# Values of chunk 0 in the banks of attention, and chunk 1's run of attention at beats 12 to 22

### What does this kernel compute?

```python
# attention: 4 batches, 8 heads, 576 rows, head size 64, window 128
scores = where(mask, q @ k.T / sqrt(64) + bias, -1e9)
x = softmax(scores) @ v                      # then [4, 576, 512]
# first layer, w_in 512 x 1024, w_out 1024 x 512
h = maximum(x @ w_in, 0)
x = (h * sigmoid(conv3(h)) ) @ w_out
# second layer, w_val and w_out 512 x 512
gate = sigmoid(conv5_causal(x))
y = (gate * (x @ w_val)) @ w_out2
```

### Which lines change?

Chunk 0's values go to banks 6, 4, 5, 7 in place of 0, 1, 2, 3. Chunk 1's run of attention moves two beats later and waits for those values to be read. GpSimd makes the low half of the second panel of value weights in one go at beat 1 of chunk 1, in place of a piece in each of beats 2 to 5. ScalarE computes the gate of the last rows of chunk 0 at beat 8 of chunk 1, in place of the last beat of chunk 0.

```diff
@@ -57,6 +57,7 @@
 FIRST_SLOTS, FIRST_CLOSE = (1, 3, 5, 7), DOWN0
 EVEN_SLOTS, EVEN_CLOSE = (12, 14, 16, 18), 20
 ODD_SLOTS, ODD_CLOSE = (10, 12, 14, 16, 18, 20), 22
+SECOND_SLOTS, SECOND_CLOSE = (12, 14, 16, 18, 20, 22), 23
 
 PLAIN = 3
 
@@ -80,6 +81,7 @@
 
 UP_BANK = (4, 5, 6, 7, 0, 1, 2, 3)
 OUT_BANK = (0, 1, 2, 3)
+VAL0_BANK = (6, 4, 5, 7)
 
 
 LAST = CHUNKS - 1
@@ -265,7 +267,8 @@
             return banks[2] if step < FIRST and aside(step) else t_ps
 
         def val_bank(c, m):
-            return KM + m if c == LAST else m
+
+            return KM + m if c == LAST else VAL0_BANK[m] if c == 0 else m
 
         def out_bank(c, m):
             return {LAST - 1: m, LAST: KM + m}.get(c, OUT_BANK[m])
@@ -323,6 +326,9 @@
                 return 0, (), None
             if c % 2 == 0:
                 return (STEPS * (c // 2) + FIRST) // 2, EVEN_SLOTS, EVEN_CLOSE
+            if c == 1:
+
+                return STEPS // 2, SECOND_SLOTS, SECOND_CLOSE
             return STEPS * (c // 2 + 1) // 2, ODD_SLOTS, ODD_CLOSE
 
         def slot_at(c, j):
@@ -496,8 +502,10 @@
                 if c == 0 and j == DOWN0 + P_OUT:
                     for at in range(0, PANEL, PIECE):
                         val_low(P_VAL, at)
-                if c == 1 and 2 <= j < 2 + PANEL // PIECE:
-                    val_low(P_VAL + 1, PIECE * (j - 2))
+                if c == 1 and j == 1:
+
+                    for at in range(0, PANEL, PIECE):
+                        val_low(P_VAL + 1, at)
 
             walk(slot, close, beat)
 
@@ -646,6 +654,8 @@
                     hidden_rows(c, j)
                 if c < CHUNKS and j < KW:
                     center_rows(c, j)
+                if c == 1 and j == KW:
+                    gate2_rows(0, KM - 1)
                 if c < CHUNKS and 1 <= j < KW + 1:
                     gate_rows(c, j - 1)
                 if g is not None and j < KW:
@@ -666,7 +676,9 @@
                     out_rows(*out_of(c, j))
                 if c < CHUNKS and j >= OUT0 + 2:
                     gate2_rows(c, 2 * (j - OUT0) - KM)
-                    gate2_rows(c, 2 * (j - OUT0) - KM + 1)
+                    if c > 0 or j < BEATS - 1:
+
+                        gate2_rows(c, 2 * (j - OUT0) - KM + 1)
 
 
             act.dma_start(k_all[:, :, 0:P], k_in[0, :, :, 0:P]).then_inc(qk_loaded[0], 16)
@@ -1081,7 +1093,7 @@
 
             def val(c, m):
                 if c < LAST:
-                    pe.wait_ge(g1_done, KW * (c + 1) + UP_BANK.index(m) + 1)
+                    pe.wait_ge(g1_done, KW * (c + 1) + UP_BANK.index(val_bank(c, m)) + 1)
                 else:
                     pe.wait_ge(g1_done, KW * c + m + 1)
                 if m == 0:
@@ -1109,8 +1121,10 @@
 
             def down(c, m, part):
                 if part == 0:
-                    if c > 0:
+                    if c > 1:
                         pe.wait_ge(g2_done, KM * (c - 1) + m + 1)
+                    elif c == 1:
+                        pe.wait_ge(g1_done, KW + UP_BANK.index(m) + 1)
                     else:
                         pe.wait_ge(g1_done, KM + m + 1)
                 for k in range(KM * part, KM * part + KM):
@@ -1146,6 +1160,12 @@
                     if c > 0 and first_of_run(g):
 
                         pe.wait_ge(g1_done, KW * c + KM)
+                    if c == 1 and first_of_run(g):
+
+                        pe.wait_ge(g2_done, KM - 1)
+                    if c == 1 and first_of_run(g - 1):
+
+                        pe.wait_ge(g2_done, KM)
                     slot(g)
                 if closed is not None:
                     close(closed)
```

### What did one profiled run look like?

How to read it: one execution, slowest core, us unless ns; L and a number is a source line. 1 busy time by engine, 2 the same in 40 slices (tenths; PEclk the granted TensorE clock), 3 DMA queues, 4 the chain that set the end, 5 groups by cost and what they waited for, 6 DMA issues and landing times.

```text
span 433.2 us, 10214 instructions
## 1 busy us (share of the span) xinstructions
PE 418.6 (97%) x3680; PEld 384.8 (89%) x3680; DVE 317.1 (73%) x1109; ACT 275.7 (64%) x885; POOL 86.6 (20%) x121
## 2 busy tenths in 40 slices
PE   7879999699999999999999999999999999999997
PEld 5557689698899989998889988998889999999997
DVE  5978969768966788288994788378894778457750
ACT  3867883957668754587767854487666954276132
POOL 2142659620002300050000500032000320023000
PEclk9999999979999999999999999999999999999999
DMA  8873220002112002300223002120211000000002
GB/s 296 313 264 92 73 76 2 0 2 73 42 53 75 2 6 72 127 2 2 76 64 101 2 3 74 58 71 2 75 50 67 2 2 2 28 29 2 0 17 94
DMA packets 24274, 25.84 MB, mean 60 GB/s; under 512 B 6048, under 2 KB 18336, under 8 KB 24224
## 3 DMA queue, kind: packets, MB, share of 16 engines
q1 hardware_dynamic: 23696, 24.93, 17.8%
q10 hardware_dynamic: 528, 0.26, 0.2%
HBM read 20.47 MB, written 4.72 MB: 58 GB/s over the span
## 4 chain that ended last, share of the span: by engine, by line
PE 78%; DVE 13%; ACT 5%; issue 2%; DMA 1%; DVEq 0%; ACTq 0%
PE bank L1019 20%; PE bank L1020 20%; PE bank L1021 20%; PE bank L993 6%; PE bank L946 5%; PE bank L962 5%; PE bank L1072 2%; DVE gate L864 2%; DVE conv L806 2%; ACT conv L593 1%; DVE wide_all L712 1%; DVE probs_all L712 1%; DVE wide_all L744 1%; ACT bank L584 1%; DMA k_all<-k_t 1%
## 5 line engine op out<-in xcount | busy, mean ns | idle before, releaser
L1019 PE MATMUL bank<-g_hi,w_hi 128*128 128x288 f32 x384 | 115.9, 302 | 0.0
L1020 PE MATMUL bank<-g_lo,w_hi 128*128 128x288 f32 x384 | 113.3, 295 | 0.0
L1021 PE MATMUL bank<-g_hi,w_lo 128*128 128x288 f32 x384 | 113.1, 295 | 0.0
L475 POOL TENSOR_TENSOR g_lo<-conv,g_hi 128x288 fp32r<-128x288 f32 x64 | 52.9, 828 | 287.6 <-ACT g_hi L606 287.5
L1019 PE MATMUL bank<-x_hi,w_hi 128*128 128x290 f32 (+1 forms) x352 | 105.2, 299 | 3.5 <-issue 3.5
L806 DVE SCALAR_TENSOR_TENSOR conv<-bank,taps,conv 128x288 f32<-128x288 f32 (+1 forms) x128 | 65.6, 514 | 55.7 <-ACT conv L593 55.4
L1020 PE MATMUL bank<-x_lo,w_hi 128*128 128x290 f32 (+1 forms) x352 | 105.2, 299 | 0.0
L1021 PE MATMUL bank<-x_hi,w_lo 128*128 128x290 f32 (+1 forms) x352 | 104.8, 298 | 0.0
L1019 PEld LDWEIGHTS bank<-g_hi,w_hi 128*128 128x128 f32 x384 | 72.2, 188 | 0.2 <-POOL g_lo L475 0.2
L1020 PEld LDWEIGHTS bank<-g_lo,w_hi 128*128 128x128 f32 x384 | 72.3, 188 | 0.0
L1021 PEld LDWEIGHTS bank<-g_hi,w_lo 128*128 128x128 f32 x384 | 72.2, 188 | 0.0
(11 more groups left out here) (63 smaller groups left out, 592.4 us busy)
## 6 DMA issues: line engine op xcount, KB each, us to landing
w_raw<-panels SPq DMA_DIRECT2D x12, 512.0 KB, 6.3
y_t<-y_sb SPq DMA_DIRECT2D x32, 144.0 KB, 1.7
q_tile<-q_t SPq DMA_DIRECT2D x16, 256.0 KB, 3.1
v_tile<-v_tiles SPq DMA_DIRECT2D x16, 256.0 KB, 2.8
k_all<-k_t SPq DMA_DIRECT2D x15, 256.0 KB, 3.8
q_tile<-q_t SPq DMA_DIRECT2D x4, 128.0 KB, 2.9
k_all<-k_t SPq DMA_DIRECT2D x4, 128.0 KB, 3.0
v_tile<-v_tiles SPq DMA_DIRECT2D x4, 128.0 KB, 2.6
```

The costliest lines, as they stand in the source:

```text
L475: pool.tensor_tensor(g1_lo[:, m, :], conv[n % DEPTH][:, :], g1_hi[:, m, :], ALU.subtract).then_inc(g1_lo_done, 1)
L1019: pe.matmul(out, w_hi[:, p, col:col + P], hi(k), start=start, stop=False)
L1020: pe.matmul(out, w_hi[:, p, col:col + P], lo(k), start=False, stop=False)
L1021: last = pe.matmul(out, w_lo[:, p, col:col + P], hi(k), start=False, stop=stop)
```

### How fast was the old version?

| what | value |
|---|---|
| time, median of 3 | 433.66 us (433.41 to 434.07) |
| the profiled execution | 435.01 us, span 433.2 us |
| mean granted TensorE clock | 0.992 |
| busy TensorE / VectorE / ScalarE / GpSimd | 418.6 / 317.1 / 275.7 / 86.6 us |
| TensorE's share of the chain that ended last | 78% |
| longest single idle of TensorE within its work | 3.5 us, before line 1019 |

### What happened to the run time?

New time over old: 0.9887, so faster.

The changed kernel takes 429.14 us (median of five executions, 428.67 to 430.24), where the kernel before took 434.07 us (median of five, 433.41 to 434.22; the 433.66 us ahead of the prediction are the median of the first three of these). The ratio is 0.9887, with a 95% interval of 0.9865 to 0.9908: 4.93 us less, between 4.0 and 5.9. The profiled execution took 428.67 us with a span of 426.9 us; the one of before had 435.01 and 433.2 us.

What follows compares the result with a forecast made beforehand. TensorE was taken to bound the kernel. From 433.66 us, less 3.45 for the idle and 2.76 for the clock, plus 0.4 for new waits, it predicted 427.9 us, range 427.0 to 429.6.

Steps and rivals of the forecast that it cites:

- Two releasers, both moved: TensorE's 3.45 us idle before chunk 0's `val`: bank 0 free at 85.22 us, last low weights at 86.52; change removes both.
- The start right behind `up`: Chunk 0's `val` starts right at the end of chunk 1's `up`, low pieces ending near 80 us: 3.45 us gained.
- ScalarE's part: Bank 6 wants chunk 1's third gated rows, in a chain ScalarE starts earlier, no longer idle 2.49 us before chunk 0's last gate.
- The new waits, 0.3 to 0.5 us: Waits at beats 12 and 14 for chunk 0's values, and attention's slot and close two beats nearer chunk 2: 0.3 to 0.5 us.
- the strongest way to a slower kernel: Softmax piles onto the taps: six attention slots wait 0.8 us each, clock loses 2.8 us; about 435 us, given little chance.
- The clock, 2.76 us: Two `val` products after the idle: 24 matmuls take 3.17 us at full clock, not 5.93 at half: 2.76 us gained.

### Why was the prediction right, and where its clock term was too large?

**The main cause.** TensorE sat idle for 3.45 us between chunk 1's `up` products and chunk 0's value products, and on the way out of that idle its clock was at half. The change ends the idle: in the profiled executions the values start 0.14 us after the last `up` matmul, and from a landmark ahead of the change to one behind it the kernel is 5.8 us shorter, which is 3.45 us of idle and 2.7 us of clock less a new wait of 0.37 us. The medians fell by 4.93 us. The idle less the new wait makes 3.1 us of them by the same profiles; the rest, about 1.8 us, is the clock's share and what executions differ by, which the medians don't tell apart.

**Two releasers, both moved: right.** The prediction read the idle as two waits that end close to each other, the low half of the value weights at 86.52 us and the bank at 85.22 us. With the pieces of the weights early and nothing else, 2.10 us of the idle stayed, now released by the bank, and the kernel took 432.63 us against 434.02 for the kernel before. With the bank moved but the pieces late, 2.02 us stayed, and it took 431.63 us. Only both together end it.

**The start right behind `up`: right, with ScalarE's part misplaced.** Both releasers were expected before 83 us. They came at 79.27 us (weights) and 80.33 us (third gated rows). The prediction counted ScalarE's earlier start for the bank, which did not need it. With the gate of chunk 0's last rows put back into its old place, the third gated rows still end 0.8 us before the values and these start at once, but attention's first slot waits 1.81 us and not 0.37. That kernel took 430.18 us in its profiled execution, where the changed kernel took 428.67 us, both with the clock held, and 431.94 us in the median.

**The new waits, 0.3 to 0.5 us: right in size.** The one new wait is 0.37 us, at beat 12. The prediction gave no working for this term, so that it came out is in part luck: with ScalarE's gate in its old place the same wait was 1.81 us. The later run of attention cost nothing else that the profile shows: behind it TensorE waits twice in the whole kernel, for 0.30 and 0.38 us, as it did before (0.31 and 0.40 us), and VectorE's softmax never made it wait in that run, so the strongest way to a slower kernel, waits in all six slots and a second fall of the clock, did not come.

**The clock, 2.76 us: the mechanism right, the size too large.** The term that was mis-sized is "5.93 us for 24 matmuls, where 3.17 us would do", taken for every execution. It is what one profiled execution lost. That the idle caused it is shown: with the idle filled by 24 matmuls whose result nothing uses, and nothing else changed, the values started as late as before and their 24 matmuls took 3.34 us. But in four profiled executions of the kernel before the stretch took 4.69, 5.74, 5.93 and 6.03 us against 3.35 us with the clock held, a cost of 1.3 to 2.7 us, and of its 19 timed executions on one chip two had a mean clock of 1.00, nine of 0.995 to 0.996 and eight of 0.992. The median span of the kernel with the idle filled was 1.2 us below that of before (its device time only 0.3 us: 433.76 against 434.02), so a typical execution loses 1.2 us, and not 2.7, to the clock. Worked out the other way, from the medians of before and after, the clock's share is the 1.8 us above; between 1.2 and 1.8 the runs don't decide. The profiled execution of before, at 435.01 us, stood above all five timed ones of its series (433.41 to 434.22), and I took its 2.76 us off a median of 433.66 us. With 1.2 us for the clock the sum is 433.66 - 3.45 - 1.2 + 0.4 = 429.4 us; measured were 429.14 us, and forecast 427.9. In the differences, 5.8 us were forecast and 4.93 us measured.

**Left open.** With the idle filled, the device time is 2.0 to 3.5 us above the profiled span, where it is 1.8 us for the other kernels. Why that is so no run shows. For the three kernels with about 2 us of idle left (1.81 to 2.10 us), the clock held there in the profiled executions, but 3 of 5 (the pieces late), 4 of 7 (the pieces alone) and 3 of 6 (the gate put back) timed ones had a mean clock below 0.999. One of them is known to have fallen in the first 14 us. That the rest fell in the idle is argued from the changed and the filled kernel, where none of 5 and none of 10 did; it was not seen in a timeline.

### What carries over to other kernels?

An idle of the bounding engine can have a second releaser close behind the first: read when each semaphore of the wait was ready, from the other engines' timelines, before one part alone is moved; here the later one moved alone gave 1.4 us, and the whole change, which moved both, 4.9. Where two products share banks, let the later one take the banks whose last reader comes first in the order of work, not the banks with the lowest numbers; what used those banks next has to move along, here attention, at a new wait of 0.37 us. And a clock term read from one profiled execution belongs to that execution: compare its time with the median first, and take the term at the size that the spans and mean clocks of many executions bear out.

### What did the runs show of the hardware?

TensorE's clock, in rows: after idles of 3.44 to 3.45 us it was at 0.50, 1.2 GHz, in all four profiled executions of the kernel before, and it came back to 1.00 after about 3 us of work in one, about 5 us in a second, and 6 us or so in the others. After idles of 2.10, 2.02 and 1.81 us it stayed at 1.00 in the profiled executions. The Trainium skill, "TensorE: Matmul & The Clock Gate", section "What's actually happening", says that the monitor behind the clock runs freely and isn't set to the kernel's start, so that the same kernel changes level at a moment that varies from run to run. These traces agree: one program and one idle lost between 1.3 and 2.7 us.

The clock also fell early in some executions, where it cost hardly anything. In the kernel with the low pieces put back it was at 0.64 from 10 to 14 us:

```profile
10.00:14.00 4.00, 4.00 (x45) 2.44 (x42) 3.74 (x23) 3.36 (x16) 0.00 (x0) 0.64 1.06 379
```

TensorE shows no idle in that window, and VectorE is busy for 3.74 of the 4 us. With the clock held, in the kernel with ScalarE's gate put back, the same instructions wait three times for VectorE:

```profile
8.94 0.41 PE L966 MATMUL bank<-identity,wide_all 128*128 128x128 f32 x2 [1.63 <-DVE wide_all L752]
...
10.32 0.44 PE L966 MATMUL bank<-identity,wide_all 128*128 128x128 f32 x2 [0.16 <-DVE wide_all L752]
11.08 0.44 PE L966 MATMUL bank<-identity,wide_all 128*128 128x128 f32 x2 [0.33 <-DVE wide_all L752]
...
13.82 0.66 PE L966 MATMUL bank<-identity,wide_all 128*128 128x128 f32 x4 [0.42 <-DVE wide_all L752]
14.40 0.88 PE L954 MATMUL bank<-k_all,q_tile 64*64 64x192 f32 x16
```

From the first of these rows to the last it is 5.46 us. With the low clock the same stretch took 5.57 us in the kernel with the pieces put back (9.30 to 14.87 us), and 5.52 us in the second profiled execution of the filled kernel (9.18 to 14.70 us, clock 0.72 from 10 to 15 us). The slower matmuls filled the time in which TensorE would have waited. So a mean clock below 1.00 doesn't tell by itself that time was lost: behind the idle of 3.45 us, where TensorE waited for nothing once the values had started, it cost 1.3 to 2.7 us, and here 0.1 us.
